# First tile's 16 partitions stored ahead, x cut at 64 partitions, and eleven zero products before x

## The diff under test

x is loaded in 64 and 30 partitions instead of 80 and 14. The 64 no longer wait for the zeroing of partitions 64 to 127, and run one piece ahead. VectorE first zeroes `xm`, and TensorE multiplies it by itself eleven times before its first piece of x. Of each stage-1 piece of the first batch, the 16 partitions that the first tile reads are stored first; the other 80 are stored later, between other loads. SyncE's order ahead of the slots changes as shown. Three small tensors are no longer overlaid by later ones, and `s1[6]` and `s1[7]` lie in `wraw`.

```diff
-XCUT = 80
+XCUT = 64
+WARM = 11
...
+            FIRST = GROUPS * 4
+            def store_first(c):
+                sp.wait_ge(s1_copied, c + 1)
+                sp.dma_start(sc_v[0:FIRST, c * CH:(c + 1) * CH, :],
+                             s1[c][0:FIRST, :, :].rearrange("p a (n d) -> p (a n) d", d=D)).then_inc(first_out, 16)
             def store_stage1(c):
                 bt, i, b = c // NCH, c % NCH, s1_buf(c)
+                done = FIRST if bt == 0 else 0
                 sp.wait_ge(s1_copied, c + 1)
-                sp.dma_start(sc_v[bt * 96:(bt + 1) * 96, i * CH:(i + 1) * CH, :],
-                             s1[b][:].rearrange("p a (n d) -> p (a n) d", d=D)).then_inc(s1_out[b], 16)
+                sp.dma_start(sc_v[bt * 96 + done:(bt + 1) * 96, i * CH:(i + 1) * CH, :],
+                             s1[b][done:96, :, :].rearrange("p a (n d) -> p (a n) d", d=D)).then_inc(s1_out[b], 16)
...
+            load_x_top(0)
             for c in range(NCH):
-                load_x(c)
+                if c + 1 < NCH:
+                    load_x_top(c + 1)
+                load_x_rest(c)
             sp.dma_start(c_raw[:], coltf.rearrange("(k p) c -> p k c", p=P)).then_inc(c_in, 16)
             load_wi(0)
-            for c in range(4):
-                store_stage1(c)
-            load_wi(1)
-            for c in range(4, NCH):
-                store_stage1(c)
             for q in range(2):
                 load_tw(q, q)
-            load_wo(0)
-            store_m(0)
-            for b in range(NCH):
-                sp.wait_ge(s1_out[b], 16)
+            load_wi(1)
+            for c in range(NCH):
+                store_first(c)
+            sp.wait_ge(first_out, 16 * NCH)
             for q in range(2):
                 load_z(q, q)
+            for c in range(2):
+                store_stage1(c)
+            store_m(0)
+            load_wi(2)
             load_m(0)
+            load_wo(0)
             store_m(1)
-            load_wi(2)
+            store_stage1(2)
+            load_m(1)
             load_wi(3)
-            load_m(1)
+            load_x(NCH)
+            store_stage1(3)
+            load_x(NCH + 1)
+            store_stage1(4)
             load_wo(1)
...
+            pe.wait_ge(zeros_done, 1)
+            for i in range(WARM):
+                mm(p_se[:, 0:PAIRS], xm[:, 0:P], xm[:], start=True, stop=True)
             pe.wait_ge(f_in, 16)
             for c in range(NCH):
                 stage1(c)
...
+            nc.vector.memset(xm[:], 0.0).then_inc(zeros_done, 1)
             nc.vector.memset(half[:], 0.5)
```

More of the change, by code:

```diff
@@ L80, in fft_mlp_mlp @@
         early = ExitStack()
+        c_raw, f_raw, m_row = sb("c_raw", [P, 2, CW], F32), sb("f_raw", [P, P], F32), sb("m_row", [1, 512], F32)
         x_raw = [sb(f"x_raw{i}", [P, CH, D], F32, early) for i in range(6)]
-        c_raw = sb("c_raw", [P, 2, CW], F32, early)
         wi_raw, wo_raw = sb("wi_raw", [P, 2, FF], F32, early), sb("wo_raw", [P, FB, D], F32, early)
         x_raw += [sb(f"x_raw{i}", [P, CH, D], F32, early) for i in range(6, NCH)]
[L85 to L88, removed]
+        s1 = {i: sb(f"s1_{i}", [96, 2, 512], F32, early) for i in (0, 2, 3, 4, 5, 1)}
+        for i in (6, 7):
+            s1[i] = wraw[i - 6][0:96, :].rearrange("p (a f) -> p a f", a=2)
         early.close()
@@ L106, in fft_mlp_mlp @@
         x_in = [sem(f"x_in{b}") for b in range(NCH)]
+        zeros_done, first_out = sem("zeros_done"), sem("first_out")
         x_pad, z_fold, z_edge = [sem("x_pad0"), sem("x_pad1")], sem("z_fold"), sem("z_edge")
@@ L211, in _, with load_x_top, load_x_rest @@
             x_v = x.rearrange("b (p i) d -> (b p) i d", i=HALF)
-            def load_x(c):
+            def load_x_top(c):
+                bt, i, b = c // NCH, c % NCH, c % NCH
+                if bt == 1:
+                    sp.wait_ge(st1_done, i + 1)
+                sp.dma_start(x_raw[b][0:XCUT, :, :], x_v[bt * NB:bt * NB + XCUT,
+                                                         i * CH:(i + 1) * CH, :]).then_inc(x_in[b], 16)
+            def load_x_rest(c):
                 bt, i, b = c // NCH, c % NCH, c % NCH
@@ L216, in load_x @@
                     sp.wait_ge(x_pad[b % 2], b // 2 + 1)
[L217 to L221, removed]
-            sc_v = scratch.rearrange("(q i) d -> q i d", i=HALF)
+                sp.dma_start(x_raw[b][XCUT:NB, :, :], x_v[bt * NB + XCUT:(bt + 1) * NB,
+                                                          i * CH:(i + 1) * CH, :]).then_inc(x_in[b], 16)
+            def load_x(c):
+                load_x_top(c)
+                load_x_rest(c)
+            sc_v = scratch.rearrange("(q i) d -> q i d", i=HALF)
+            FIRST = GROUPS * 4
[3 more added lines that the diff above has]
+                             s1[c][0:FIRST, :, :].rearrange("p a (n d) -> p (a n) d", d=D)).then_inc(first_out, 16)
             def store_stage1(c):
                 bt, i, b = c // NCH, c % NCH, s1_buf(c)
+                done = FIRST if bt == 0 else 0
                 sp.wait_ge(s1_copied, c + 1)
-                sp.dma_start(sc_v[bt * 96:(bt + 1) * 96, i * CH:(i + 1) * CH, :],
-                             s1[b][:].rearrange("p a (n d) -> p (a n) d", d=D)).then_inc(s1_out[b], 16)
+                sp.dma_start(sc_v[bt * 96 + done:(bt + 1) * 96, i * CH:(i + 1) * CH, :],
+                             s1[b][done:96, :, :].rearrange("p a (n d) -> p (a n) d", d=D)).then_inc(s1_out[b], 16)
             def load_wi(t):
@@ L260, in load_tw @@
                 sp.dma_start(tw[q][:], tw_v[:, bass.ds(m * 2, 2), :]).then_inc(t_in[q], 16)
+            load_x_top(0)
             for c in range(NCH):
-                load_x(c)
+                if c + 1 < NCH:
+                    load_x_top(c + 1)
+                load_x_rest(c)
             sp.dma_start(c_raw[:], coltf.rearrange("(k p) c -> p k c", p=P)).then_inc(c_in, 16)
             load_wi(0)
-            for c in range(4):
-                store_stage1(c)
-            load_wi(1)
-            for c in range(4, NCH):
-                store_stage1(c)
             for q in range(2):
                 load_tw(q, q)
-            load_wo(0)
-            store_m(0)
-            for b in range(NCH):
-                sp.wait_ge(s1_out[b], 16)
+            load_wi(1)
+            for c in range(NCH):
+                store_first(c)
+            sp.wait_ge(first_out, 16 * NCH)
             for q in range(2):
                 load_z(q, q)
+            for c in range(2):
+                store_stage1(c)
+            store_m(0)
+            load_wi(2)
             load_m(0)
+            load_wo(0)
             store_m(1)
-            load_wi(2)
+            store_stage1(2)
+            load_m(1)
             load_wi(3)
-            load_m(1)
+            load_x(NCH)
+            store_stage1(3)
+            load_x(NCH + 1)
+            store_stage1(4)
             load_wo(1)
[L285 to L288, removed]
+            load_x(NCH + 2)
+            store_stage1(5)
+            load_x(NCH + 3)
+            for c in range(6, NCH):
+                store_stage1(c)
+            load_wo(2)
             for c in range(NCH + 4, 2 * NCH):
                 load_x(c)
+                if c == NCH + 5:
+                    load_wo(3)
             def store_r(tile):
@@ L319, in slot @@
                     store_m(FOLD_SLOT[g - 2][0])
+                if g == 5:
+                    for b in range(NCH):
+                        sp.wait_ge(s1_out[b], 16)
                 c = batch1_chunk(g, 5)
@@ L615, in copy_stage1 @@
                 if c >= NCH:
+                    act.wait_ge(first_out, 16 * NCH)
                     act.wait_ge(s1_out[b], 16 * s1_before(c))
```

## What the kernel has to compute

```python
X = np.fft.fft(x, axis=1)          # x: 2 x 3008 x 256
X = np.fft.fft(X, axis=2).real     # -> 6016 tokens x 256
h = X @ w_in                       # 256 -> 2048
g = np.where(h >= 1, h, np.where(h <= -1, 0.0, (h + 1) ** 2 / 4))
Y = g @ w_out                      # 2048 -> 256
h2 = Y @ w_in2                     # 256 -> 2048
out = np.maximum(0.01 * h2, h2) @ w_out2
```

## Baseline

| what | before |
|---|---|
| time, median of 3 runs (lowest to highest) | 1042.42 us (1041.1 to 1042.68) |
| the profiled execution: its time, its span | 1044.41 us, 1042.6 us |
| busy share of TensorE, VectorE, ScalarE, GpSimd | 98%, 75%, 50%, 24% |
| TensorE's share of the chain that ended last | 96% |
| TensorE waiting for z (DVE zf), once | 5.2 us |
| TensorE waiting for the first x, once | 6.4 us |

### Its profile

How to read it: one execution, slowest core, us unless ns; L and a number is a source line. 1 busy time by engine, 2 the same in 40 slices (tenths; PEclk the granted TensorE clock), 3 DMA queues, 4 the chain that set the end, 5 groups by cost and what they waited for, 6 DMA issues and landing times.

```text
span 1042.6 us, 17908 instructions
## 1 busy us (share of the span) xinstructions
PE 1019.6 (98%) x6056; PEld 888.9 (85%) x6056; DVE 778.5 (75%) x1486; ACT 518.1 (50%) x920; POOL 250.5 (24%) x200
## 2 busy tenths in 40 slices
PE   7799899999999999999999999999999999999997
PEld 3576788888888888888888888888888888888897
DVE  1599788877877877877877877877887787787631
ACT  3365555544545544544544544554544554454443
POOL 1000122222222222222222222222222222222243
PEclk9799999999999999999999999999999999999999
DMA  9852220100100100100010010010010020000000
GB/s 282 242 170 71 87 61 6 51 2 6 51 0 1 46 9 0 26 29 0 15 40 0 5 48 0 5 50 0 5 50 0 5 50 0 5 21 1 1 21 19
DMA packets 25099, 38.62 MB, mean 37 GB/s; under 512 B 3327, under 2 KB 16522, under 8 KB 25070
## 3 DMA queue, kind: packets, MB, share of 16 engines
q1 hardware_dynamic: 25070, 38.25, 13.2%
HBM read 25.76 MB, written 12.47 MB: 37 GB/s over the span
## 4 chain that ended last, share of the span: by engine, by line
PE 96%; DVE 2%; DMA 1%; ACT 1%; issue 0%; SPq 0%; ACTq 0%
PE p_h L394 25%; PE p_y2a L394 14%; PE p_y2b L394 14%; PE p_eo L394 13%; PE p_y1a L394 13%; PE p_y1b L394 13%; PE p_so L394 2%; PE p_se L394 1%; DMA wo_raw<-w_out 0%; DMA x_raw<-x 0%; DVE g_lo L803 0%; DVE h L826 0%; ACT s L618 0%; DVE h L846 0%; DVE wo_lo L772 0%
## 5 line engine op out<-in xcount | busy, mean ns | idle before, releaser
L372 POOL TENSOR_TENSOR g_lo<-g,g_hi 128x512 fp32r<-128x512 f32 (+1 forms) x192 | 246.7, 1285 | 785.6 <-DVE g_lo L803 759.3
L686 ACT ACTIVATE g<-p_h 128x512 f32<-128x512 f32 (+1 forms) x184 | 109.8, 597 | 261.3 <-PE p_h L394 261.3
L822 DVE SCALAR_TENSOR_TENSOR e_full<-xm,w1m,p_eo 128x256 f32<-128x256 f32 x183 | 87.8, 480 | 180.1 <-PE p_eo L394 179.8
L693 ACT CAST g_hi<-g 128x512 fp32r<-128x512 f32 (+1 forms) x192 | 118.7, 618 | 185.2 <-DVE g L809 185.2
L846 DVE SCALAR_TENSOR_TENSOR h<-a,h 128x512 f32<-128x512 f32 x192 | 159.2, 829 | 0.0
L677 ACT ACTIVATE a<-h,half 128x512 f32<-128x512 f32 x192 | 138.3, 720 | 15.7 <-DVE h L840 15.7
L394 PE MATMUL p_h<-y_hi,wi_hi 128*128 128x512 f32 (+1 forms) x368 | 144.6, 393 | 0.8 <-ACT y_hi L718 0.8
L394 PE MATMUL p_h<-y_hi,wi_lo 128*128 128x512 f32 (+1 forms) x368 | 144.2, 392 | 0.0
L394 PE MATMUL p_h<-y_lo,wi_hi 128*128 128x512 f32 (+1 forms) x368 | 142.9, 393 | 0.0
L809 DVE TENSOR_TENSOR g<-p_h,g 128x512 f32<-128x512 f32 (+1 forms) x184 | 125.1, 680 | 18.4 <-ACT g L686 18.4
L826 DVE TENSOR_TENSOR h<-h,a 128x512 f32<-128x512 f32 x192 | 131.3, 684 | 1.8 <-ACT a L677 1.8
(11 more groups left out here) (118 smaller groups left out, 2127.2 us busy)
## 6 DMA issues: line engine op xcount, KB each, us to landing
stage_scratch<-s SPq DMA_DIRECT2D x16, 384.0 KB, 4.1
z<-stage_scratch SPq DMA_DIRECT2D x24, 256.0 KB, 3.6
out<-y_out SPq DMA_DIRECT2D x46, 128.0 KB, 2.3
x_raw<-x SPq DMA_DIRECT2D x16, 320.0 KB
tw<-twid SPq DMA_DIRECT2D x24, 128.0 KB, 3.3
wi_raw<-w_in SPq DMA_DIRECT2D x4, 512.0 KB, 5.8
wo_raw<-w_out SPq DMA_DIRECT2D x4, 512.0 KB, 9.7
wraw<-w_in SPq DMA_DIRECT2D x4, 512.0 KB, 4.4
```

The source lines that it names most:

```text
L372: nc.gpsimd.tensor_tensor(g2_lo[l2 % 2][:, 0:w], g2[l2 % 2][:, 0:w], f32(g2_hi[l2 % 2][:, 0:w]), ALU.subtract).then_inc(g2_lo_done, 1)
L686: nc.scalar.mul(g2[n2 % 2][:, 0:w], h2_bank(n2)[:, 0:w], 0.01).then_inc(leak_done, 1)
L693: nc.scalar.copy(g2_hi[n2 % 2][:, 0:w], g2[n2 % 2][:, 0:w]).then_inc(g2_hi_done, 1)
L822: nc.vector.scalar_tensor_tensor(e_full[n % 2][:], xm[:], w1m[:, f:f + 1], eo_bank(n)[:, 0:PAIRS], ALU.mult, ALU.add).then_inc(e_done, 1)
```

## Expected

TensorE, busy nearly without a gap once both loops run, was taken to set the end, so only the first 45 us count. 1042.4 us plus 4.6 us gave 1047.0, taken as 1046.7 us, range 1042.6 to 1049.4.

## Measured

About level: a run takes 0.35% more time than it did.

| what | before | after |
|---|---|---|
| time, median of 7 runs each (lowest to highest) | 1042.79 us (1041.1 to 1044.58) | 1046.66 us (1045.98 to 1047.15) |
| ratio after to before, 95% interval | | 1.0035 [1.0023, 1.0047] |
| profiled execution: its time, its span | 1044.41 us, 1042.6 us | 1046.59 us, 1044.8 us |
| TensorE waiting for z, once | 5.2 us | 11.0 us |
| second stage starts (first `p_se<-tw,zf` matmul) | 35.10 us | 40.41 us |

The account below looks back on a forecast made before the run.

Parts of the forecast that it names:

- slower: Whole kernel: time rises by over 0.2%, chance 0.73; within 0.2% had 0.16 and faster by over 0.2% had 0.11.
- z sooner: Ahead of the second stage: small stores let z be issued near 26 us instead of 28.3, but z does not come last.
- Zero products: Before the first stage: they end near 8.5 us, pieces then run at full clock, and the stage ends about 0.6 us earlier.
- The start: Second stage: starts at about 39.7 us, 4.6 us later than before, because the first w_out quarter lands late.
- the sum: Whole kernel: 1042.4 us plus 4.6 us of later second-stage start gives 1047.0 us; 1046.7 us was taken.
- the 4.3 us that follow it: Between w_out's landing and the second stage: ScalarE and VectorE need 4.3 us until TensorE starts on z.
- The mechanism of the lateness: Ahead of the second stage: w_out queues behind other transfers and the m load's wait, issued near 31.0 us, landed near 35.6.
- What follows keeps its length: From the second stage on: everything takes as long as before, so the late start passes whole into the time.
- TensorE's clock: After TensorE's gap before the second stage: half clock stays as before, since the gap gets longer, not shorter.

## Review

### Why the prediction was right, and where it was not

Forecast were 1046.7 us and "slower" at 0.73; measured were 1046.66 us and a ratio of 1.0035. The main cause is the one that the prediction named: the first quarter of w_out, which ScalarE splits before it touches z, comes late, and with it TensorE's second stage. In the trace ScalarE waits 8.91 us for it (3.15 us before), and the second stage starts at 40.41 us instead of 35.10. Two runs show that this is the cause. With that one load issued early and all else of the change kept, the kernel took 1039.15 us, 0.43% less than the kernel before. With that one load moved back in the kernel before, and nothing else changed, it took 1047.18 us, 0.32% more. Of the 0.43%, the changed buffer layout has the larger part: alone in the kernel before it took 0.24% off the time. If the two add up, the earlier z, the zero products and the rest of the edit are left with about 0.2%; they were not timed one by one.

Term by term:

- **z sooner, and worth nothing.** Forecast was z issued near 26 us; it was issued at 25.58 us, 2.75 us earlier than before, and then lay unused until ScalarE came to it at 38.56 us. Right.
- **Zero products.** Forecast were an end near 8.5 us and a first stage that ends 0.6 us earlier. They ended at 8.82 us, x at full pace followed, and the first stage ended 0.46 us earlier (22.56 against 23.02 us). Right, and hidden behind w_out.
- **The start, 4.6 us forecast, 5.31 us measured.** The m store's wait was put at the 2.9 us it had before and took 4.16 us; the w_out transfer was put slightly under 5 us and took 3.98 us. The first mis-size outweighs the second; it comes from the two large stores queued ahead, for with them moved behind the w_out load the m store took 1.88 us. There are two small slips in the sum: a landing at 35.6 us and the 4.3 us that follow it give 39.9 us and not 39.7, and 0.3 us are taken off the total without a reason.
- **The mechanism of the lateness, half right.** The prediction made w_out late by SyncE's wait for the m store. With the load issued ahead of that wait it landed 0.4 us sooner for 4.11 us of earlier issue, and with the two large stores moved behind it, it was issued 2.6 us sooner and landed 0.1 us sooner. Only with the stores and the w_in quarter both out of that stretch was an earlier issue, at 28.38 us, followed by an earlier landing, at 32.06 us. The load has lost its place in the queue, and the wait on SyncE and the transfers around it overlap: taking either away alone leaves the other.
- **"What follows keeps its length": wrong.** The eleven tiles from the first to the last copy of `y_out` took 842.4 us in both traces of the old buffer layout and 839.9 us in the changed kernel's. With the new layout alone in the kernel before, the loop took 839.9 us and the time fell to 1040.99 us, ratio 0.9976, about 2.5 us. The prediction passed over the moved buffers, for no row told that they could matter.

So the point forecast came out closer than its reasons deserve, and that is luck: a start that was 0.7 us worse than forecast, a loop gain of 2.5 us that was not forecast, and a base, the median before, that lies below the traced execution. The traced executions differ by 2.4 us at the last `y_out` copy (4.9 us of late start less 2.5 us of loop), the ratio of the times gives 3.7 us. That gap fits the spread of the kernel before: its seven executions go from 1041.1 to 1044.58 us, and the traced one, at 1044.41 us, is among its longest.

The granted clock (TensorE's, as a share of 2.4 GHz) says what may set its shorter executions apart. The kernel before was timed in 46 more executions beside the experiments: 16 of them show a mean of 0.992 and took 1041.24 to 1043.5 us; the other 30 show 0.989 or 0.990 and took 1043.06 to 1045.33 us. In the traces of the kernel before and of the changed kernel the clock drops to 0.50 (1.2 GHz) twice after waits of TensorE between 94 and 117 us, and its mean from 90 to 125 us is 0.90; in two of the eight traced executions it stays at 1.00 there. That is 3.5 us of clock, 0.003 of the whole, about the difference between the two groups. A faster loop would not raise the mean, since the loop runs at 1.00 in all eight traces. So the shorter executions look like ones in which the clock did not drop, and not like ones with the faster loop. The changed kernel's seven executions show 0.988 or 0.990. None of the shorter ones of the kernel before was traced, so this stays an inference.

In the second stage and the first hidden products TensorE's clock does what was forecast. It is at 0.50 when TensorE comes back from 5.2 us of idling before and from 11.0 us after, and it stays there for about the same time, some 10.7 and 10.5 us from the start of the second stage (six `p_eo` products take 1.92 us in either).

### What to carry to other kernels

When a load moves down an issue queue, look at which engine takes it first and what that engine does next in its own order: here z was hastened by 2.75 us and then waited behind a weight split that stood ahead of it in ScalarE's stream. Issuing a load ahead of a wait is not enough if large transfers stand around it; give the transfer that is needed first its place ahead of them. And a change of buffer addresses that is a side effect of an edit should be timed alone, since here it was worth 2.5 us, about half of the 5.3 us by which the edit's main effect delayed the second stage.

### What the runs showed of the hardware that was not expected

**The buffer layout changed the pace of a TensorE loop that never waits.** 842.4 us in two traces of the old layout, 839.8 to 839.9 us in all six of the new one, 0.3% less, at a granted clock of 1.00 and with TensorE busy without a gap from 200 to 1000 us in all eight. Ten executions with the new layout alone stayed between 1040.04 and 1041.88 us, while the kernel before, in the same series, ran from 1041.55 to 1045.33 us. Which buffer's address does it, and by what path, was not tried.

**The moment at which TensorE reaches full pace shifts by about 2 us between executions with the same instructions ahead of it, and the end of those instructions by 1.1 us.** The granted-clock row shows 1.00 in this stretch throughout, so the rise is read from the pace of the products. The zero products (start us, us) of the changed kernel:

```profile
1.21 7.61 PE L425 MATMUL p_se<-xm 128*128 128x256 f32 x22 [1.21 <-DVE xm L781]
```

and of the run with the early w_out load, whose instructions up to there are the same:

```profile
1.21 6.51 PE L425 MATMUL p_se<-xm 128*128 128x256 f32 x22 [1.21 <-DVE xm L781]
```

In the changed kernel two or three of these products are at work in each half microsecond until 6.5 us and four from then on; in the other run it is four from 4.5 us on. Since x waits for the end of these products, the first stage starts 1.1 us apart (8.82 and 7.72 us). The Trainium skill, "TensorE: Matmul & The Clock Gate", Part 1, says of the matmuls ahead of that rise that their number is "run-variable"; the traces here agree, with 6.51 to 7.62 us for the same 22 records in five kernels. A difference of a microsecond at the start of two single traces is therefore no evidence for an edit.

**The same waits drop TensorE's clock in one trace and not in another.** Between 94 and 117 us TensorE waits four times in all eight traces, for `xo_hi`, `xo_lo`, `y_hi` and `h`, 0.7 to 2.4 us each. From 90 to 125 us the mean granted clock is 0.90 in four of the traces, 0.95 in two and 1.00 in two, a difference of up to 3.5 us of clock. Each trace is of another kernel, so their own timing may have a part in it; the two groups in the mean clock of the kernel before speak for a change from one execution to the next.
